# One reciprocal instruction instead of two halves in the norm factor of an attention stage

**Profiler page.** How to read it: one execution, slowest core, us unless ns; L and a number is a source line. 1 busy time by engine, 2 the same in 40 slices (tenths; PEclk the granted TensorE clock), 3 DMA queues, 4 the chain that set the end, 5 groups by cost and what they waited for, 6 DMA issues and landing times.

```text
span 1670.5 us, 26819 instructions
## 1 busy us (share of the span) xinstructions
PE 1626.5 (97%) x10392; PEld 1543.1 (92%) x10392; DVE 1219.6 (73%) x1477; ACT 835.1 (50%) x1315; POOL 184.4 (11%) x185
## 2 busy tenths in 40 slices
PE   7988999999999999999999999999999899999998
PEld 5767999999999999999999999999998788888887
DVE  5767888887588754777777776776774887888876
ACT  7765555555455443444444544554553444444443
POOL 7654222220112100000000000000000000000000
PEclk9999999999999999999999999999999999999999
DMA  7894588879788455553444664424449744444442
GB/s 285 287 319 163 178 298 300 299 291 335 252 312 303 181 182 216 204 216 138 144 151 152 236 256 151 142 104 142 142 154 337 258 147 131 126 127 126 129 128 82
DMA packets 189757, 339.40 MB, mean 203 GB/s; under 512 B 14528, under 2 KB 132288, under 8 KB 189632
## 3 DMA queue, kind: packets, MB, share of 16 engines
q1 hardware_dynamic: 183520, 320.92, 55.1%
q10 hardware_dynamic: 6112, 16.78, 2.8%
HBM read 191.89 MB, written 145.75 MB: 202 GB/s over the span
## 4 chain that ended last, share of the span: by engine, by line
PE 61%; DVE 11%; DMA 7%; ACT 6%; issue 5%; SPq 2%; POOL 0%; ACTq 0%; DVEq 0%; POOLq 0%
PE pair L915 34%; PE pair L948 16%; PE pair L979 8%; PE pair L981 4%; DMA out_dram<-s 3%; DVE ring L1394 2%; ACT ring L1112 2%; DVE s L1470 1%; DMA weight_items<-out_w 1%; DVE e L1601 1%; SPq L522 1%; DMA u_elu<-e 1%; ACT e L1236 1%; DMA weight_items<-out_x 1%; DVE sum L1423 1%
## 5 line engine op out<-in xcount | busy, mean ns | idle before, releaser
L915 PE MATMUL pair<-ring,wreg 128*128 128x384 f32 x5040 | 883.4, 335 | 10.4 <-ACT s L1257 2.3
L915 PEld LDWEIGHTS pair<-ring,wreg 128*128 128x128 f32 x5040 | 875.1, 188 | 18.0 <-ACT s L1127 4.3
L979 PE MATMUL pair<-wreg,ring 128*128 128x512 f32 x1008 | 354.9, 397 | 4.0 <-DVE s L1470 1.9
L1470 DVE TENSOR_TENSOR s<-s,pair 128x768 f32<-128x768 f32 (+1 forms) x216 | 190.6, 882 | 132.1 <-PE pair L915 101.3
L981 PE MATMUL pair<-wreg,ring 128*128 128x256 f32 x1008 | 281.8, 280 | 0.0
L948 PE MATMUL pair<-ring,wreg 128*128 128x384 f32 x1512 | 262.2, 334 | 0.0
L948 PEld LDWEIGHTS pair<-ring,wreg 128*128 128x128 f32 x1512 | 262.1, 188 | 0.0
L979 PEld LDWEIGHTS pair<-wreg,ring 128*128 128x128 f32 x1008 | 189.2, 188 | 51.9 <-DVE s L1470 3.6
L1394 DVE TENSOR_TENSOR ring<-raw,ring 128x1024 fp32r<-128x1024 f32 (+1 forms) x162 | 180.4, 1132 | 73.0 <-ACT ring L1112 57.9
L981 PEld LDWEIGHTS pair<-wreg,ring 128*128 128x128 f32 x1008 | 190.0, 189 | 0.0
L1236 ACT ACTIVATE e<-e 128x768 f32<-128x768 f32 x72 | 61.0, 847 | 176.1 <-DVE e L1601 176.1
(11 more groups left out here) (113 smaller groups left out, 1598.5 us busy)
## 6 DMA issues: line engine op xcount, KB each, us to landing
wreg<-weight_items SPq DMA_DIRECT2D x70, 512.0 KB, 6.4
raw<-u_elu SPq DMA_DIRECT2D x34, 1024.0 KB, 7.4
u_gated<-ub SPq DMA_DIRECT2D x144, 192.0 KB, 3.2
weight_items<-out_w SPq DMA_DIRECT2D x50, 512.0 KB, 4.5
weight_items<-out_x SPq DMA_DIRECT2D x48, 512.0 KB, 4.9
x_raw<-x_attention SPq DMA_DIRECT2D x48, 384.0 KB, 5.5
wreg<-weight_items ACTq DMA_DIRECT2D x28, 512.0 KB, 7.1
raw_k<-u_gated SPq DMA_DIRECT2D x6, 2304.0 KB, 8.3
```

Of the source, the lines that this page charges most:

```text
L915: mm = pe.matmul(dst[:, g, 0:NT], w[:, a, cols], ring[:, slot, b, kt, :], start=(i in STARTS and kt == a == b == 0), stop=(kt == 1 and a = ...
L979: pe.matmul(dst[:, 0, :], s[:, 0, 2 * c + kt, :], w[:, :, cols], start=(i in STARTS and c == kt == 0), stop=False, skip_group_check=True)
L1470: dve.tensor_tensor(acc, acc, pp, ALU.add).then_inc(s_comb, 1)
```

**Starting point.**

| what | value |
|---|---|
| median of 3 runs | 1672.25 us (1671.39 to 1673.28) |
| span of the profiled execution | 1670.5 us |
| TensorE busy (matmul) | 1626.5 us, 97% |
| VectorE busy | 1219.6 us, 73% |
| ScalarE busy | 835.1 us, 50% |
| GpSimd busy | 184.4 us, 11% |
| mean granted TensorE clock | 0.996 of full speed |
| TensorE busy, 90 to 120 us | 26.83 of 30 us, clock 0.94 |
| VectorE busy, 90 to 120 us | 19.52 of 30 us |
| ScalarE busy, 90 to 120 us | 18.74 of 30 us |
| DMA, 90 to 120 us | 0.94 busy, 319 GB/s |

**Computes.**

```python
# attention: q, k, v are (8, 8, 576, 64) float32, g_norm is (64,)
kv = np.einsum('bhsd,bhse->bhde', k, v)
out = np.einsum('bhsd,bhde->bhse', q, kv)
rms = np.sqrt(np.mean(out * out, axis=-1, keepdims=True) + 1e-06)
x = (out / rms * g_norm)              # then to (4608, 512)
# first expert layer, w_gate and w_val 512x1536, w_out 1536x512
gate = 1.0 / (1.0 + np.exp(-(x @ w_gate)))
x = (gate * (x @ w_val)) @ w_out
# second expert layer, w_in 512x2048, w_out 2048x512
h = x @ w_in
y = np.where(h > 0.0, h, np.exp(np.minimum(h, 0.0)) - 1.0) @ w_out
```

**Change tried.** The reciprocal of the 128x320 tile `rms` was made in two instructions of 160 columns each, the first at the end of VectorE's step in which the batch's root is taken, the second at the end of the next step. Now one instruction of 320 columns stands in the first of these places. The semaphore `s_rinv` counts one per batch instead of two, and the two waits on it in ScalarE's stream follow.

```diff
@@ ScalarE's step(p)
                 if valid(p, LM + 1) and ends_batch(p - LM - 1):
                     b = (p - LM - 1) // NP
-                    act.wait_ge(s_rinv, 2 * b + 2)
+                    act.wait_ge(s_rinv, b + 1)
                     wait_count(act, s_rb, 2 * NP * (b - 1))
                     act.activation(r_hi[:, b % 2, :], rinv[:, :], ACT.Copy).then_inc(s_rhi, 1)
                 if valid(p, LM) and ends_batch(p - LM):
                     act.wait_ge(s_ms, p - LM + 1)
-                    wait_count(act, s_rinv, 2 * ((p - LM) // NP))
+                    wait_count(act, s_rinv, (p - LM) // NP)
                     act.activation(rms[0:D, :], MS[0:D, 0:ODD], ACT.Sqrt, bias=eps_col[0:D, 0:1]).then_inc(s_rms, 1)
@@ VectorE's step(p)
-                for m in range(2):
-                    if valid(p, LM + m) and ends_batch(p - LM - m):
-                        b = (p - LM - m) // NP
-                        dve.wait_ge(s_rms, b + 1)
-                        wait_count(dve, s_rlo, b)
-                        cols = slice(m * ODD // 2, (m + 1) * ODD // 2)
-                        dve.reciprocal(rinv[:, cols], rms[:, cols]).then_inc(s_rinv, 1)
+                if valid(p, LM) and ends_batch(p - LM):
+                    b = (p - LM) // NP
+                    dve.wait_ge(s_rms, b + 1)
+                    wait_count(dve, s_rlo, b)
+                    dve.reciprocal(rinv[:, :], rms[:, :]).then_inc(s_rinv, 1)
```

**Outcome.** The edit hardly moved the run time (-0.42%).

The kernel after takes 1664.77 us (median; 1658.74 to 1668.42) against 1672.25 us before: ratio 0.9958, 95% interval 0.9941 to 0.9974. It is 7.5 us faster.

A forecast was written before the change was run, and what follows sets the result against it. No single engine limits attention; a chain through the norm factor lengthens each batch's end. Up to 2.27 us gained less about 0.5, some 1.7 us, times seven gives 12 us: 1660.5 us, likely 1654 to 1669.

The forecast's parts named there:

- That the change adds no reciprocal work: On VectorE at each batch end: 1.14 us of reciprocal only moves forward, one instruction of about 2.28 us replacing two halves.
- That both waits for the factor vanish: At a batch end, ScalarE's 2.69 us wait to write r_hi and TensorE's 1.64 us wait for r_lo both go.
- That each batch gives back about 0.5 us: At each batch end the K-V copy starts about 1.14 us later, delaying TensorE's last transpose; about 0.5 us is lost.
- Seven batches at 1.7 us and nothing from the tail: Seven batch ends in the full attention pipeline gain 1.7 us each, 12 us; in the eighth's tail order matters little.
- That loads and stores could eat part of it: In attention, the steps' loads and stores could catch up with a quicker pipeline, so not all gain shows; no size given.
- The strongest way to slower: VectorE's longer hold delays K-V copy and transposes 1.14 us in eight batches, loads cancel the gain: about 1681 us; slower 0.03.
- the gain of 2.27 us: At an attention batch end, the most the long step could shorten: from 5.82 us to the plain step's 3.55 us.

**Why the prediction was right in direction, and its gain too large.**

The change makes the kernel 7.5 us faster (1664.77 against 1672.25 us), inside the forecast range of 1654 to 1669 us, because the norm factor is ready before ScalarE and TensorE come to it. The factor is a reciprocal on VectorE, from which ScalarE makes a high part (`r_hi`) and GpSimd a low part (`r_lo`) for TensorE. In the kernel before, its second half stood at the end of VectorE's next step, and ScalarE stood 23.7 us for it over eight batches and TensorE's matmuls 10.4 us for `r_lo` behind it. After, those are 2.6 us and nothing. The proof is by place: with both halves, as two instructions, in the first place the kernel took 1662.97 us (ratio 0.9955, that of the change is 0.9958); with one whole reciprocal in the second place it took 1679.35 us, slower than before (ratio 1.0060).

**That the change adds no reciprocal work: right.** One instruction of 320 columns takes 2.139 us, two of 160 took 2.28 us. This is 0.14 us eight times, and the run with two instructions in the first place was no slower.

**That both waits for the factor vanish: right.** `r_hi` was forecast to start 0.2 us after the reciprocal's end; in the timeline after it starts at 96.55, the reciprocal ends at 96.38, and `r_lo` is done 0.47 us before its use. The Trainium skill says (PSUM — Partial Sum Buffer, Engine vs sequencer instructions) that the queues of ScalarE, VectorE and GpSimd are strictly first in, first out. The traces agree: in the kernel before ScalarE stood 2.69 us for `r_hi`, and its next copy of the transposes, behind it, started 3.08 us after TensorE's K-V products (99.68 to 102.76) where one without such a wait started with them (96.13); after the change the K-V copy stands in the same way behind VectorE's reciprocal.

**That each batch gives back about 0.5 us: wrong in size, and this is the term that made the gain too large.** The forecast knew the price: the copy of the K-V products (the tile `kv`) is queued behind the longer reciprocal, and TensorE's last transpose needs it. But it read this price from one batch and took it for seven. Long steps fell only to 4.58 us in that batch and to 4.9 us in the three before it, where plain steps are 3.55 us: 1.03 to 1.35 us were given back. With these in place of 0.5 us the same sum, 7 x (2.27 - 1.35) to 7 x (2.27 - 1.03), gives an estimate of 6.4 to 8.7 us. Two things were missing.

In three batches the low part of a weight piece, 0.95 to 0.98 us, stands between the reciprocal and the copy. It stood there in the kernel before too (0.62 to 0.67 us), and TensorE did not wait for the copy in these batches as long as the reciprocal ahead of it took 1.14 us. VectorE's timeline after, in one of them, with TensorE's last transpose:

```profile
62.53 2.13 DVE L1389 RECIPROCAL rinv<-rms 128x320 f32<-128x320 f32 x1
...
64.60 0.98 DVE L1397 TENSOR_TENSOR wreg<-raw_w,wreg 128x512 fp32r<-128x512 f32 x1
...
65.50 0.46 DVE L1375 COPY kv<-pair 64x64 f32<-64x64 f32 x2
...
66.10 0.30 PE L827 MATMUL pair<-ident,qkv 128*128 128x128 f32 x1 [1.16 <-DVE kv L1375]
```

In the batch from which the forecast was read, nothing stands between them, but the reciprocal started late: 1.74 us after the K-V products (92.50 to 94.24), where it had started 1.10 us after them before the change (96.13 to 97.23). The rows ahead of it show why:

```profile
91.39 0.38 ACT L1040 ACTIVATE o<-pair 128x256 f32<-128x256 f32 x1 [0.66 <-DMA x_attention<-o]
...
92.55 0.91 DVE L426 TENSOR_TENSOR sq_lo<-sq,sq_hi 128x256 fp32r<-128x256 f32 x1 [1.75 <-POOL sq L794]
```

ScalarE stood 0.66 us until a store had landed, GpSimd's square and VectorE's work behind it came later by as much, and with them the reciprocal. With a ninth slot for the outputs `o`, and nothing else added to the change, ScalarE waited for no store, the reciprocal of this batch started 1.11 us after the K-V products and the long step was 3.95 us: 0.40 us given back, within the 0.3 to 0.5 us that were forecast for the copy. So the working was right for the batch that it was read from, but for the store; it was wrong to take the other batches as equal.

In later batches a sum (`x_raw`) or a low part for the expert layers stands in front of the copy as well (long steps of 5.93 and 5.22 us). In all, TensorE's transposes wait 7.7 us for this copy, against 2.5 us before. That a hold there is paid in full is shown by a run with 1.089 us more of it per batch, 8.7 us in all: 1674.71 us, 9.9 us slower than the change.

**Seven batches at 1.7 us and nothing from the tail: the batches won less, and the tail made up for some.** The thirteenth pair's K-V products start 0.85 us earlier, and from there they win 1.58, 1.20, 1.25 and 0.43 us per batch (starts 55.19, 72.31, 89.04, 105.50 and 124.05 us before; 54.34, 69.88, 85.41, 100.62 and 118.74 us after, for the same pairs). The last pair's are 4.8 us ahead (136.01 against 131.17). The tail after it was forecast as even and wins another 2.8 us, to 7.7 us at the first matmul of the expert layers. That the forecast time was missed by only 4.3 us is in part luck: the tail, and what the clock gave, made up for some of what the batches did not win.

**That loads and stores could eat part of it: right as a warning, small in this kernel.** ScalarE's waits for attention's stores rise from 1.6 to 3.2 us, and one of them is the 0.66 us above. They also bound what can be won next: with the K-V copy put between the two halves the kernel took 1664.77 us, no less than with the change, since those waits rose to 11.0 us; with a ninth slot for `o` added it took 1659.12 us (ratio 0.9922), and with the first sums of the next stage one step later 1657.82 us (0.9917), the last step not clear of noise.

**The strongest way to slower** was that the copy is delayed by 1.14 us in each batch and nothing is won. Its first half came nearly true, 1.03 to 1.35 us were paid in the four batches above. Its second did not, since TensorE's wait for the factor was real and went whole.

A part of the 7.5 us goes with the granted clock, of which the forecast said nothing. In the kernel before, the K-V products behind two of the stops for `r_lo` took 1.93 and 2.07 us where others took 1.20 us. These ended the long steps of 6.48 and 5.82 us, and the step behind each took 4.26 and 4.72 us. The long steps without such slow products took 5.36 and 5.35 us, and the steps behind them 3.54 and 3.55 us. So the gain of 2.27 us (5.82 less 3.55) was read from a batch in which the clock had fallen too; by the other two it would have been 1.8 us. Over 41 to 161 us the clock was 0.96 of full speed before and 0.99 after. Of 58 executions of the kernel before that ran beside the experiments, the 16 with a mean clock of 0.998 took 1670.4 us in the mean; of the seven of the kernel after, the four at 0.998 took 1665.1 us. That is 5.3 us at the same clock, and TensorE's waits for `r_lo` and for the K-V copy together fell by 10.4 - (7.7 - 2.5) = 5.2 us. An estimate from both: some 5 us are the waits themselves, and some 2 us the clock, which was 0.9966 in the mean before and 0.9980 after. No run changed the clock alone, so this split is not shown.

**What to carry to other kernels.**

In a pipeline over in-order engines the place of an instruction can matter more than its length: look for the engine that stands for a result, and ask what stands between this result and the input it had long had. Before a long instruction is moved forward, list what queues behind it in its new place, in every round and not in one: here the K-V copy followed right behind the reciprocal in two batches, but in three a weight piece of 0.95 to 0.98 us stood between, and in two a piece of work for the next stage. When an improvement gives nothing though its wait is gone, read the waits again: the next limit, here a ring of buffers one slot too short, is then in the list.

**What the runs showed of the hardware.**

Reciprocals cost VectorE mostly by their columns: 1.140 us for 160 columns, 2.139 us for 320, so from these two sizes (2.139 - 1.140) / 160 = 6.2 ns per column and about 0.14 us fixed; a plain copy of the same 320 columns took 0.314 us. The same 160 columns behind another reciprocal took 1.089 us.

Stores of 288 KB landed in 3.0 us in the median and 5.1 us at most in the kernel before, in 3.4 and 5.2 us after the change, and in 3.8 and 6.5 us with the copy between the halves: in these traces the stores took longer as the steps grew closer. No run changed the traffic alone.
